# Reordered seam, first unit and tail, and output step 3 of each unit with seven products

### What is the reference?

```python
def reference(q, k, v, tau, moe.., moe2..):           # q, k, v: (2, 6016, 256)
    qn = q / (norm(q, axis=1) + 1e-06); kn = k / (norm(k, axis=1) + 1e-06)
    s = kn.transpose(0, 2, 1) @ qn / tau              # (2, 256, 256)
    a = softmax(s)
    x = (v @ a).reshape(12032, 256)
    x = (1 / (1 + exp(-(x @ w_gate))) * (x @ w_val)) @ w_out      # d_ff 1536
    h = x @ w2_in                                                 # d_ff 2048
    return (h - tanh(h)) @ w2_out
```

### What does the change do?

The list of plain output steps loses step 3, which is then done with seven products in every unit. In the seam PE runs the opening of the next gate between the two parts of O(6); ACT and DVE take some of their steps in another order. In the first unit two groups of stores are issued after the first three ring loads, and some high parts are made inside a chunk rather than behind it. In the last unit the low parts of steps 9 to 15 go from POOL to DVE, and PE ends with three first halves and then three second halves.

```diff
-    PLAIN_O = (0, 3, 7, 8, 10, 12, 14)
+    PLAIN_O = (0, 7, 8, 10, 12, 14)
...
-        COMB_HI_AT = [1, 2, 4, 5, 7, 8, 10]
+        COMB_HI_AT, COMB_HI_WITHIN = {1: 0, 4: 2, 7: 4, 10: 6}, {3: 1, 6: 3, 9: 5}
...
# SyncE, rest_of_tile and what runs before it
                     load_p(t, m, first)
+                    if first and m == PLAIN:
+                        store_o_plain(COMBS - 1)
+                        store_s_parts(FOLDS - 1)
...
-            for n in range(FOLDS):
+            for n in range(FOLDS - 1):
                 store_s_parts(n)
-                if 1 <= n <= COMBS - P_COMBS:
+                if 1 <= n < COMBS - P_COMBS:
                     store_o_plain(P_COMBS + n - 1)
...
# GpSimd, both_subs
+                if not nxt:
+                    lo_of_plain(t, PAIRS - 1, w)
+                    lo_of_plain(t, PAIRS, w)
+                    sum_out(t, 0, w)
+                    return
                 for k in range(PAIRS - 1, BOTH):
...
-                    if not nxt and k == PAIRS + 2:
-                        sum_out(t, 0, w)
...
# ScalarE, first_chunk, then both_subs
+                if j in COMB_HI_WITHIN:
+                    hi_of_comb(COMB_HI_WITHIN[j])
...
                 hi_of_g(t, PAIRS - 1, w)
-                hi_of_g(t, PAIRS, w)
                 if not nxt:
+                    hi_of_g(t, PAIRS, w)
...
                 hold_a(gate_steps, gate_copied, n, nxt, *before)
+                hi_of_g(t, PAIRS, w)
                 hold_d(gate_steps, gate_copied, n, nxt, *before, SEAM_M5)
...
+                hi_of_g(t, PAIRS + 5, w)
                 hold_val(n, nxt)
-                hi_of_g(t, PAIRS + 5, w)
...
# VectorE
+            def last_lo_of_plain(t, k, w):
+                whole = g_source(t, k)[:, W - w:W + w].rearrange("p (c n) -> p c n", c=2)
+                dve.wait_ge(p_hi_made, BOTH * t + k + 1)
+                dve.tensor_tensor(plain_part(k, LO)[:, :, tail(w)], whole,
+                                  plain_part(k, HI)[:, :, tail(w)].bitcast(F32), ALU.subtract
+                                  ).then_inc(last_lo_made, 1)
...
                 if not nxt:
-                    turn_out(t, 0, w)
+                    for k in range(PAIRS + 1, BOTH):
+                        last_lo_of_plain(t, k, w)
+                        if k == PAIRS + 5:
+                            turn_out(t, 0, w)
                     return
...
-                add_val(n, 0, nxt)
                 sums_of_g(t, PAIRS + 5, w)
                 lo_of_g(t, PAIRS + 5, w)
+                add_val(n, 0, nxt)
...
# TensorE, both_subs
-                O(t, PAIRS - 2, w)
                 if nxt:
+                    opening_of_o(t, PAIRS - 2, w)
                     opening_of_seam(t, nxt)
+                    end_of_o(t, PAIRS - 2, w)
                     O(t, PAIRS - 1, w)
...
-                for k in range(PAIRS - 1, BOTH - 1):
+                for k in range(PAIRS - 2, BOTH - G2_SLOTS):
                     O(t, k, w)
-                opening_of_o(t, BOTH - 1, w).then_inc(last_steps, 1)
-                o_half(t, BOTH - 1, w, 1).then_inc(last_steps, 1)
+                for k in range(BOTH - G2_SLOTS, BOTH):
+                    mm = opening_of_o(t, k, w)
+                mm.then_inc(last_steps, 1)
+                for k in range(BOTH - G2_SLOTS, BOTH):
+                    mm = o_half(t, k, w, 1)
+                mm.then_inc(last_steps, 1)
```

More of the change, by code:

```diff
@@ L416, in attn_two_mlp_kernel @@
         o_made, m_copied, out_summed = sem("o_made"), sem("m_copied"), sem("out_summed")
-        last_steps = sem("last_steps")
+        last_steps, last_lo_made = sem("last_steps"), sem("last_lo_made")
         out_turned, stored = sem("out_turned"), sem("stored")
@@ L1486, in _ @@
                 if j in COMB_HI_AT:
-                    hi_of_comb(COMB_HI_AT.index(j))
+                    hi_of_comb(COMB_HI_AT[j])
             act.wait_ge(u_a_stored, 16 * 8 * FOLDS)
@@ L2320, in opening_of_o @@
                 if is_plain(t, k):
-                    pe.wait_ge(p_lo_plain, plain_no(t, k) + 1)
+                    if t == TILES - 1 and k > PAIRS:
+                        pe.wait_ge(last_lo_made, k - PAIRS)
+                    else:
+                        pe.wait_ge(p_lo_plain, plain_no(t, k) + 1)
                     mm = o_half(t, k, w, 0)
```

### Where does the old version spend its time?

The page is one execution under the profiler, slowest core; times in us unless marked ns, Lnnn a source line. Parts: engine busy times, 40 slices in busy tenths (PEclk is TensorE's granted clock), DMA queues, the critical chain, the costliest instruction groups (busy, mean ns, idle before and its releaser), DMA issues.

```text
span 2228.0 us, 30577 instructions
## 1 busy us (share of the span) xinstructions
PE 2174.3 (98%) x10672; PEld 1853.0 (83%) x10672; DVE 1507.1 (68%) x2170; ACT 1301.4 (58%) x2087; POOL 1461.6 (66%) x1048
## 2 busy tenths in 40 slices
PE   9998899999999999999999999999999999999997
PEld 8876788888888888888998888888888888888996
DVE  6867766676676686676675676577577667568562
ACT  5644664665665575575575575475476466466463
POOL 1668775776676676577576577476577476576556
PEclk9999999999999999999999999999999999999999
DMA  9879766467466566567667566656646646646644
GB/s 340 290 254 339 254 240 222 158 246 223 161 231 211 193 221 222 190 228 245 196 230 247 190 206 230 191 185 232 194 175 228 206 161 248 199 144 237 227 168 144
DMA packets 294968, 484.62 MB, mean 218 GB/s; under 512 B 201248, under 2 KB 212768, under 8 KB 294816
## 3 DMA queue, kind: packets, MB, share of 16 engines
q1 hardware_dynamic: 285888, 447.05, 59.7%
q0 software_dynamic: 6352, 33.82, 4.0%
q10 hardware_dynamic: 2576, 1.80, 0.3%
HBM read 427.03 MB, written 55.57 MB: 217 GB/s over the span
## 4 chain that ended last, share of the span: by engine, by line
PE 79%; DVE 8%; POOL 7%; ACT 3%; issue 2%; DMA 1%; SPq 1%; DVEq 0%; ACTq 0%; POOLq 0%
PE up L1979 44%; PE acc L1979 19%; PE x_acc L1979 12%; PE x_acc L2006 4%; POOL g_lo L908 2%; POOL g L947 2%; DVE t_even L1782 1%; ACT g L1330 1%; DVE func_out L1709 1%; DVE up L1677 1%; DVE up L1684 1%; DVE up L1686 0%; POOL g L939 0%; DVE v_in L1771 0%; DVE v_in L1782 0%
## 5 line engine op out<-in xcount | busy, mean ns | idle before, releaser
L1979 PE MATMUL up<-vt_hi,ring 128*128 128x512 f32 (+1 forms) x1848 | 561.9, 385 | 0.0
L908 POOL TENSOR_TENSOR g_lo<-func_out,g_hi 128x512 fp32r<-128x512 f32 (+1 forms) x253 | 314.6, 1267 | 366.3 <-ACT g_hi L1224 364.4
L1672 DVE TENSOR_TENSOR held<-up,held 128x512 f32<-128x512 f32 (+1 forms) x204 | 138.1, 677 | 425.7 <-PE up L1979 425.1
L1979 PE MATMUL acc<-g,ring 128*128 128x256 f32 (+3 forms) x1992 | 398.5, 338 | 11.4 <-POOL g L939 11.4
L1979 PEld LDWEIGHTS up<-vt_hi,ring 128*128 128x128 f32 x1848 | 347.1, 188 | 62.6
L1979 PE MATMUL up<-x_hi,ring 128*128 128x512 f32 (+1 forms) x1296 | 396.4, 387 | 0.0
L1979 PEld LDWEIGHTS acc<-g,ring 128*128 128x128 f32 x1992 | 323.3, 190 | 49.9 <-issue 14.3
L1979 PE MATMUL up<-vt_lo,ring 128*128 128x512 f32 (+1 forms) x924 | 359.6, 389 | 2.4 <-DVE up L1686 0.6
L1224 ACT ACTIVATE g_hi<-func_out 128x512 fp32r<-128x512 f32 (+1 forms) x264 | 160.1, 620 | 208.4 <-DVE func_out L1709 169.7
L1979 PEld LDWEIGHTS up<-x_hi,ring 128*128 128x128 f32 x1296 | 244.5, 189 | 42.9
L1979 PE MATMUL up<-x_lo,ring 128*128 128x512 f32 (+1 forms) x648 | 251.5, 388 | 9.9 <-DMA ring<-w_plain 9.9
(11 more groups left out here) (298 smaller groups left out, 4167.1 us busy)
## 6 DMA issues: line engine op xcount, KB each, us to landing
ring<-w_sums SPq DMA_DIRECT2D x176, 896.0 KB, 5.9
ring<-u_records SPq DMA_DIRECT2D x132, 896.0 KB, 5.9
ring<-o_plain SPq DMA_DIRECT2D x88, 512.0 KB, 4.2
d_ring<-d_records SPq DMA_DIRECT2D x70, 512.0 KB, 5.9
ring<-w_plain SPq DMA_DIRECT2D x24, 512.0 KB, 4.6
qk_in<-in_q SPq DMA_DIRECT2D x29, 384.0 KB, 4.1
u_records<-g POOLq DMA_DIRECT2D x12, 896.0 KB, 11.2
out_rows<-out_sb SPq DMA_DIRECT2D x160, 64.0 KB, 2.1
```

What stands on the lines that cost most here:

```text
L908: pool.tensor_tensor(g1_lo[:, i, tail(w)], func_out[:, i, 0:w], g1_hi[:, i, tail(w)].bitcast(F32), ALU.subtract).then_inc(g_lo_made, 2 if ...
L1672: dve.tensor_tensor(u2, up[B_][:, cut], held[:, HELD_A, cut], ALU.add).then_inc(summed, 1)
L1979: mm = pe.matmul(psum, a, b, start=start and n == 0, stop=stop and n == 2, skip_group_check=shared_bank)
```

### What were the times without the change?

| what | us |
|---|---|
| median of three runs | 2229.85 |
| the profiled execution's own time | 2229.89 |
| its span in the profile | 2228.0 |
| PE busy (granted clock 0.995 of full) | 2174.3 (98%) |
| DVE / ACT / POOL busy | 1507.1 / 1301.4 / 1461.6 |
| PE's one wait for the first `w_plain` load, ending at 231.30 | 9.9 |
| last DVE low part that PE needs there (L1724), start of its first pair | 228.08 |
| PE period with a plain output step, full width (1832.01 to 1839.51) | 7.50 |
| PE period with a seven-product output step (1824.68 to 1832.01) | 7.33 |
| PE's last wait in the tail, for L939, ending at 2208.33 | 3.88 |
| end of PE's last matmuls / of the span | 2222.3 / 2228.0 |

### What did the forecast say?

PE, busy 98% of the span, was taken as the bound, so only its waits could give time: 2229.85 - 13 - 6.5 - 4 - 2 + 33 = 2237 us, range 2216 to 2247.

### Did it help?

Run time went up by 2.0%.

| kernel | median us | ratio to before, 95% interval | mean granted clock | span |
|---|---|---|---|---|
| before | 2229.85 | 1 | 0.995 | 2228.0 |
| after | 2276.05 | 1.0203 [1.019, 1.0215] | 0.989 | 2270.4 |

The account below looks back on a forecast made before the run.

Parts of the forecast that it names:

- step 3: Output step 3 with seven products: PE's period 7.50 to 7.33 us, but PE waits +3 us in 11 units, +33.
- the seam: Between units: gate's opening covers the wait inside O(6), earlier sums remove the one before O(14); about -13 us.
- The 2 us that step 3 was to save: Output step 3, all units: PE's period falls from 7.50 to 7.33 us, about -2 us.
- First unit and tail: First unit: shorter 9.9 us wait for weights, -4 us; last unit: DVE shares low parts, shorter second-half end, -6.5 us.

### Why was the prediction wrong: slower, but by 46 us and not by 7?

**The main cause** is output step 3 with seven products. Put alone into the kernel before, it took the time from 2230.8 to 2275.2 us, 44.4 of the 46.2 us. Taken out of the changed kernel, it left 2230.9. With it in place and the next unit's v cut out of GpSimd's middle work in 10 of 11 units, the time was 2241.8. So most of the delay comes from the low parts of v in GpSimd's queue, which the longer step 3 pushes into VectorE's way.

Of the 39 us between the forecast of 2237 and the measured 2276, the seam makes 24 (13 us of gain were forecast, and alone it cost 11.3) and step 3 makes 13 (33 - 2 = 31 us were forecast, and alone it cost 44.4).

The units show where each part falls. Times in us from the first matmul of a unit's hidden steps to that of the next unit, in the profiled execution; the fourth column is the shortest of the seventh to tenth unit, one without loss of clock:

| kernel | time | 2nd to 4th unit (these fold weights) | a later unit (no fold) |
|---|---|---|---|
| before | 2229.85 | 176.6 to 176.8 | 173.9 |
| step 3 with seven products alone | 2275.19 | 180.7 to 181.1 | 177.2 |
| new seam alone | 2242.11 | 178.3 to 180.1 | 173.4 |
| whole change | 2276.05 | 182.4 to 182.9 | 177.0 |
| whole change, low parts of v moved in GpSimd's queue | 2264.19 | 181.5 to 183.0 | 176.5 |
| whole change, low parts of v cut | 2241.83 | 178.7 to 180.6 | 173.75 |
| whole change, step 3 plain | 2230.88 | 178.4 to 180.1 | 173.4 |
| the same, value's sums first again | 2218.23 | 176.7 to 176.9 | 173.9 |

**The mechanism of step 3: right.** The prediction had GpSimd's low parts of v (3.66 us) queue in front of step 4's first sum, DVE's sum start 2 us late and stretch beside GpSimd's next operation, and TensorE wait 3 us in each of 11 units, 33 us. The trace has the idle time (1.99 us), the stretched sum (2.02 instead of 0.41 us) and TensorE's wait of 2.66 us, 11 times, 29.3 us. The slack near 1 us stands in the trace of the kernel before: DVE's g was done at 1838.16, and the product of PE that waits for this g in the kernel after began at 1839.35, 1.19 us behind it, without a wait. DVE, then PE:

```profile
1837.47 0.69 DVE L1761 TENSOR_TENSOR func_out<-up,func_out 128x512 f32<-128x512 f32 x1
```

```profile
1839.35 0.39 PE L1979 MATMUL up<-x_lo,ring 128*128 128x512 f32 x1
```

**Its size: too small.** Two things were left out. The delay is not over with the wait: with step 3 alone changed, a unit with no loss of clock took 177.18 us (1302.23 to 1479.41) instead of 173.92 (1277.03 to 1450.95), 3.26 us more, 35.9 in 11 units. And TensorE's granted clock fell to half behind, or at the end of, 9 of the 11 waits of that kernel, 8 in the whole change. By the difference, some 8.5 of the 44.4 us are left for the clock. The loss worked out from the mean clock grew by more, from 11 us (0.005 x 2228.0) to 30 us (0.013 x 2275.7), but a half-clock stretch often begins within the wait, where it costs nothing (7 of these 9 began 0.1 to 0.8 us ahead of the wait's end), and TensorE's next wait for GpSimd is shorter behind it (0.74 to 0.84 us instead of 1.08). Where it falls on work it costs about half its length: with step 3 plain, the third unit has one of 3.41 us and takes 180.1 us, its neighbours 178.35.

**The 2 us that step 3 was to save: not there.** The term came from TensorE's shorter period (7.33 instead of 7.50 us). With v cut as above that period is indeed 7.32 us, but the next one takes 7.55 instead of 7.28, and the unit 173.75 us against 173.4 with step 3 plain. In that next period a VectorE sum that starts beside a GpSimd low part takes 0.90 instead of 0.41 us; that this is the cause was not tested.

**The seam is the step that failed.** The prediction said that the opening of the next gate would cover TensorE's wait inside output step 6, that the earlier sums of step 13 would remove the one ahead of step 14, and that so some 13 us would go. The waits for GpSimd did go, 13.8 us of them. But the new seam alone, put into the kernel before, made it 11.3 us slower. The prediction treated a covered wait as time won and did not ask when DVE, which TensorE needs next, would be ready. DVE's two sums for step 9 were already stretched before the change (2.67 and 2.51 us beside GpSimd), so TensorE came earlier and waited for the gate's sums: 0.44 and 0.36 us in a unit that does not fold weights, in place of 0.8 and 0.43 us for GpSimd. There the seam still won 0.5 us per unit, where 1.25 were forecast. The loss is in the six units that also fold weights. Moving step 13's sums ahead of the value's sums put three stretched operations in front of them there (2.52, 2.51 and 3.17 us), and TensorE waited 1.09 to 2.12 us, with a stretch at half clock behind four of these six waits. With this one move put back on DVE and ACT, and step 3 plain, the kernel took 2218.2 us, 12.7 less than with it, although the move was worth 0.5 us in each later unit. Making it in the later units alone was not tried.

**First unit and tail: right in size.** Predicted -4 and -6.5 us; the new first unit and tail together gave 11.2 us (2242.1 to 2230.9, two kernels that differ in them alone). In the first unit TensorE starts at 226.4 instead of 231.3, and waits 8.2 us for DVE's low parts where it had waited 9.9 us for a load. In the tail the long wait of 3.88 us is gone.

The parts add up: 44.4 + 11.3 - 11.2 = 44.5 us, against 46.2 measured for all.

### What carries over to other kernels?

When a step gets more work on a helper engine, follow that engine's queue through the next step, and look for the places where VectorE and GpSimd both read SBUF alone: there a short operation can take as long as the other engine's long one (2.51 instead of 0.42 us, beside one of 2.58), and moving it can just move the collision. A wait that is covered is won only if the engine that TensorE needs next is already ahead; find its ready time first. Waits of some 2 us that recur in every unit should be priced with what the clock does behind them (here a stretch of 3.41 us at half clock at 8 of the 11 waits of 2.57 to 2.71 us). Look at units of different kinds apart: one move here gained 0.5 us in some units and cost 1.5 or more in others. A bundle of edits hides all this: here two lines and one list entry cost 57 us between them, while the rest of the bundle gave 12.6.

### What did the runs show of the hardware that was not expected?

- The clock's answer to a wait varies. In the changed kernel the wait of 2.66 us was followed by a stretch at half clock in one unit (granted 0.54 over 3.6 us) and at full clock in another (1.00), with the same instructions of TensorE ahead of the wait. In the kernel with step 3 plain and the value's sums first, TensorE's waits from 240 to 2180 us were at most 0.93 us and those behind them at most 1.14 us; its granted clock was 1.00 from 231.1 to 2214 us, and 0.996 in the mean.
- The stretch goes both ways. A GpSimd low part of 128x1024 took 2.41 us with VectorE on PSUM or idle, and also where one stretched sum started beside it (1371.65). It took 2.58 to 2.60 us where it began while one of VectorE's SBUF sums ran and a second started beside it (676.25, 1374.00), and 3.10 us where it began while a stretched low part of VectorE ran (681.35).
- In the last unit GpSimd's small sums (128x224) took 1.51 instead of 0.67 us while VectorE made its low parts, and VectorE made three in 4.41 us. Timeline of the kernel after, POOL and then DVE:

```profile
2247.37 0.67 POOL L995 TENSOR_TENSOR m_copy_a<-m_copy_a 128x224 f32<-128x224 f32 x1
2248.00 1.51 POOL L997 TENSOR_TENSOR m_copy_a<-m_copy_a 128x224 f32<-128x224 f32 x1
```

```profile
2247.53 4.41 DVE L1808 TENSOR_TENSOR g<-g_kept,g 128x896 fp32r<-128x896 f32 x3 [7.49 <-ACT g L1328]
```
